# A place in SBUF for each token third, attention through the layers without a break, and another engine for the copied weights

## The edit

`xf` becomes three tensors, one for each third; the third one takes the place of `w3_raw` and `fold_sb` of the head stage. The wait for the store of the output before `xf` is written goes. The sets of `q`, `k` and `v` buffers go from three to two, loads being issued one job ahead and not two. The 52 attention steps of the later thirds take sections 0 to 51 without a break (before: sections 0 to 23 and 30 to 57). The transposed weights are copied from PSUM to `pt` by ScalarE in the layers, straight behind the exponentials; before, VectorE did it. On VectorE the sums `x_sum` of the next third move into the gate and val sections of the last group, and scores stand first in the first gate section of the second layer. On GpSimd the normalisation moves ahead of `out_lo` and `weight_sums` in the gate section of a layer's second group, and behind them a wait for `xs_split[P3]` is added in the first. In the head, `x_hi`, `x_lo` and the weights' splitting change slots, and one remainder goes from GpSimd to VectorE.

```diff
 def step_at(sec):
-    t = sec // PASS_SECTIONS + 1
-    n = STEPS_TO[t] + sec % PASS_SECTIONS if sec >= 0 and t < NPASS else NSTEP
-    return n if t < NPASS and n < STEPS_TO[t + 1] else None
+    return HEAD + sec if 0 <= sec < NSTEP - HEAD else None
 def set_of(j):
-    return j % 3
+    return j % 2
...
-        xf = sb(ctx, "xf", [P, KB * 2 * TP], F32)
+        xf = [sb(ctx, f"xf{t}", [P, KB * TP], F32) for t in range(2)]
+        with ExitStack() as early:
+            w3_raw = [sb(early, f"w3_raw{k}", [P, IB * P // 2], F32) for k in range(3)]
+            fold_sb = sb(early, "fold_sb", [P, DM], F32)
+        xf.append(sb(ctx, "xf2", [P, KB * TP], F32))
...
 # ScalarE
             def out_copy(n):
                 act.wait_ge(pv_done, n + 1)
-                if n >= STEPS_TO[2] and n in UNIT_FIRST:
-                    act.wait_ge(out_stored[unit_of(n) % HP], 16)
                 nc.scalar.copy(out_cols(n), pv_bank(n)[:, 0:rows_of(n)]).then_inc(x_ready, 1)
+            def turned_copy(n):
+                cols = pt_cols(n)
+                act.wait_ge(turned, n + 1)
+                wait(act, pv_done, n - 1)
+                nc.scalar.copy(cols(pt[n % 2]), cols(turn_bank(n))).then_inc(pt_done, 1)
...
                 if n is not None:
                     exponentials(n)
+                if m is not None:
+                    turned_copy(m)
...
-                        for j in (P1, P5, P3, P2, P6):
+                        for j in (P1, P5, P2, P3, P6, P7):
                             x_hi(inst, j)
...
 # VectorE (turned_copy(m) goes from every section)
                 if kind == "gate":
+                    if n is not None:
+                        score(n)
                     if g % GP == G1:
                         x_lo(inst - 1, P2)
+                        x_sum(inst - 1, P4)
                         x_lo(inst - 1, P3)
-                    if n is not None:
-                        score(n)
...
                     if more and g % GP == GP - 1:
                         x_sum(inst, P5)
+                        x_sum(inst, P7)
...                                     # val
+                    if more and g % GP == GP - 1:
+                        x_sum(inst, P6)
...                                     # pair0
-                    add_up(e, 0)
-                    add_up(e, 1)
-                    if more and g % GP == GP - 1:
-                        x_lo(inst, P5)
-                        x_sum(inst, P6)
-                    add_up(e, 2)
-                    add_up(e, 3)
+                    for k in range(4):
+                        add_up(e, k)
...
 # GpSimd, gate section
                     if first_of(g):
+                        pool.wait_ge(xs_split[P3], inst)
                         weight_sums(g + 1, 0)
+                        if n is not None:
+                            normalise(n)
                     elif first_of(g - 1):
                         plain_lo(g, 1)
                         sums_lo(g, 1)
+                        if n is not None:
+                            normalise(n)
                         out_lo(g - 1)
+                        weight_sums(g + 1, 0)
                     else:
                         sums_lo(g, 1)
-                    if more and not first_of(g):
-                        weight_sums(g + 1, 0)
-                    if n is not None:
-                        normalise(n)
+                        if more:
+                            weight_sums(g + 1, 0)
+                        if n is not None:
+                            normalise(n)
```

More of the change, by code:

```diff
@@ L134 @@
         PROJECTS.append((g_ - 1,))
-PASS_SECTIONS = len(SECTIONS) // NPASS
 def project_of(g):
@@ L148, in step_at @@
 def step_at(sec):
-    t = sec // PASS_SECTIONS + 1
-    n = STEPS_TO[t] + sec % PASS_SECTIONS if sec >= 0 and t < NPASS else NSTEP
-    return n if t < NPASS and n < STEPS_TO[t + 1] else None
+    return HEAD + sec if 0 <= sec < NSTEP - HEAD else None
 def section_of(j):
-    t = JOBS[j][0]
-    return (t - 1) * PASS_SECTIONS + FIRST[j] - STEPS_TO[t]
+    return FIRST[j] - HEAD
 def set_of(j):
-    return j % 3
+    return j % 2
 def before(j):
@@ L267, in build @@
         wq_lo = [sb(ctx, f"wq_lo{m}", [P, 7 * GW], F32R) for m in range(2)]
-        q_sb = [sb(ctx, f"q_sb{b}", [P, QC], F32) for b in range(3)]
-        k_sb = [sb(ctx, f"k_sb{b}", [P, KC], F32) for b in range(3)]
-        v_sb = [sb(ctx, f"v_sb{b}", [P, KC], F32) for b in range(3)]
+        q_sb = [sb(ctx, f"q_sb{b}", [P, QC], F32) for b in range(2)]
+        k_sb = [sb(ctx, f"k_sb{b}", [P, KC], F32) for b in range(2)]
+        v_sb = [sb(ctx, f"v_sb{b}", [P, KC], F32) for b in range(2)]
         bias = [sb(ctx, f"bias{b}", [P, 2 * KW], F32) for b in range(2)]
@@ L282, in build @@
         with ExitStack() as one:
-            fold_sb = sb(one, "fold_sb", [P, DM], F32)
             wo2_hi = sb(one, "wo2_hi", [P, IB * DM], F32R)
@@ L287, in build @@
             w3_lo = [sb(one, f"w3_lo{k}", [P, IB * P // 2], F32R) for k in range(4)]
-            w3_raw = [sb(one, f"w3_raw{k}", [P, IB * P // 2], F32) for k in range(3)]
         h_hi = [sb(ctx, f"h_hi{b}", [P, 4 * TH], F32R) for b in range(2)]
@@ L357, in out_cols @@
             third, hp, b, q0, _ = JOBS[j]
-            start = hp * 2 * TP + third % 2 * TP + b * S + q0 + i * P - third * TP
-            return xf[:, start:start + rows_of(n)]
+            start = hp * TP + b * S + q0 + i * P - third * TP
+            return xf[third][:, start:start + rows_of(n)]
         def w3_cols(hf):
@@ L365, in b_block @@
         def b_block(inst, kk, c):
-            tok = inst // 2 % 2 * TP + c * TH
-            return xf[:, :].rearrange("p (k t) -> p k t", k=KB)[:, 2 * kk:2 * kk + 2, tok:tok + TH]
+            whole = xf[inst // 2][:, :].rearrange("p (k t) -> p k t", k=KB)
+            return whole[:, 2 * kk:2 * kk + 2, c * TH:(c + 1) * TH]
         def pair_of(ap):
@@ L393, in piece, with acc_at @@
             return slice(PLACE[blk] * TH, (PLACE[blk] + 1) * TH)
-        def acc_cols(e, k):
+        def acc_at(e, k):
             c, o = O_TILES[k]
-            start = o * 2 * TP + PROJECTS[e][0] // GP % 2 * TP + c * TH
-            return slice(start, start + TH)
+            start = o * TP + c * TH
+            return xf[PROJECTS[e][0] // GP][:, start:start + TH]
         O_TILES = [(1, 0), (1, 1), (0, 0), (0, 1), (1, 2), (1, 3), (0, 2), (0, 3)]
@@ L498, in store_part @@
                 sp.wait_ge(acc_done, last + 1 + max(k for k, (_, part) in enumerate(O_TILES) if part == o))
-                start = o * 2 * TP + p % 2 * TP
-                sp.dma_start(out_v[:, o, p * TP:(p + 1) * TP], xf[:, start:start + TP]).then_inc(out_stored[o], 16)
+                sp.dma_start(out_v[:, o, p * TP:(p + 1) * TP], xf[p][:, o * TP:(o + 1) * TP]).then_inc(out_stored[o], 16)
             load_k(0)
@@ L514, in _ @@
             load_wo2(5)
-            load_k(2)
-            load_q(2)
             load_wo2(6)
@@ L520, in _ @@
             load_v(1)
-            load_v(2)
             load_bias(1)
             for s in range(SLOTS + 1):
-                for j in range(3, HEAD_JOBS + 2):
-                    if s == FIRST[j - 2]:
+                for j in range(2, HEAD_JOBS + 1):
+                    if s == FIRST[j - 1]:
                         load_k(j)
                         load_q(j)
-                    if s == FIRST[j - 2] + LAG_PV:
+                    if s == FIRST[j - 1] + LAG_PV:
                         load_v(j)
@@ L553, in _ @@
                     load_quad(g + 2, 0)
-                for j in range(HEAD_JOBS + 2, len(JOBS)):
-                    if sec == section_of(j - 2):
+                for j in range(HEAD_JOBS + 1, len(JOBS)):
+                    if sec == section_of(j - 1):
                         load_k(j)
                         load_q(j)
-                    if sec == section_of(j - 2) + 1:
+                    if sec == section_of(j - 1) + 1:
                         load_v(j)
@@ L571, in _ @@
                 start = (NPASS - 1) * TP + c * TH
-                sp.dma_start(out_v[:, o, start:start + TH], xf[:, acc_cols(len(PROJECTS) - 1, k)]
+                sp.dma_start(out_v[:, o, start:start + TH], acc_at(len(PROJECTS) - 1, k)
                              ).then_inc(out_stored[o], 16)
@@ L593, in scores @@
                 if n >= HEAD:
-                    drained = n in STEPS_TO
+                    drained = n == HEAD
                     pe.wait_ge(pt_done, n if drained else n - 1)
@@ L614, in turn @@
                 else:
-                    wait(pe, scored, n + 1 if n + 1 in STEPS_TO else n + 2)
+                    wait(pe, scored, min(n + 2, NSTEP))
                 for c in chunks_of(n):
@@ L843, in _ @@
                     nc.scalar.copy(w3_hi[hf % 4][:, :], w3_raw[hf % 3][:, :]).then_inc(w3_hi_done, 1)
+                if s == 19:
+                    x_hi(0, P1)
                 if s == 20:
-                    x_hi(0, P1)
-                if s == 22:
```

(46 more changed lines are left out.)

## The computation

```python
scores = scale * np.matmul(q, k.transpose(0, 1, 3, 2))
mask = (rel >= 0) & (rel < 128)
scores = np.where(mask, scores + bias[None], -1000000000.0)
attn = softmax(scores); attn_out = np.matmul(attn, v)
x = attn_out.transpose(0, 2, 1, 3).reshape(2304, 512)
x = (1 / (1 + np.exp(-(x @ w_gate))) * (x @ w_val)) @ w_out      # d_ff 1536
out = ((x @ w1) * (x @ w2) @ w3) @ w2_out                        # d_ff 1024
```

## Where the time went without the edit

| | before |
|---|---|
| median of three runs | 956.35 us |
| lowest, highest | 954.66, 957.21 us |
| profiled execution, its own time | 955.99 us |
| its span in the profile | 954.1 us |
| mean granted clock of TensorE | 0.987 |
| PE / DVE / ACT / POOL busy | 904.3 / 567.8 / 467.6 / 621.3 us |

### One profiled run, no edit

How to read it: one execution, slowest core, us unless ns; L and a number is a source line. 1 busy time by engine, 2 the same in 40 slices (tenths; PEclk the granted TensorE clock), 3 DMA queues, 4 the chain that set the end, 5 groups by cost and what they waited for, 6 DMA issues and landing times.

```text
span 954.1 us, 15522 instructions
## 1 busy us (share of the span) xinstructions
PE 904.3 (95%) x5336; PEld 808.0 (85%) x5336; DVE 567.8 (60%) x1286; ACT 467.6 (49%) x1023; POOL 621.3 (65%) x503
## 2 busy tenths in 40 slices
PE   6999989999998899899999998999989999999998
PEld 4666778898887799887898887888979999998998
DVE  5565646665566456856556657556665555576554
ACT  6666474465545443366554554635426344335330
POOL 4468487657672976838766663685765977755940
PEclk9999999999999999999999999999989999999999
DMA  7553422122211212232223212211123222122201
GB/s 239 161 167 125 137 84 105 41 96 75 83 64 41 91 67 78 77 115 65 93 85 101 71 57 79 86 52 45 46 81 109 76 67 67 67 67 65 69 23 66
DMA packets 46141, 80.76 MB, mean 85 GB/s; under 512 B 4208, under 2 KB 27376, under 8 KB 46064
## 3 DMA queue, kind: packets, MB, share of 16 engines
q1 hardware_dynamic: 45648, 79.32, 25.3%
q10 hardware_dynamic: 416, 0.46, 0.1%
HBM read 72.94 MB, written 6.82 MB: 84 GB/s over the span
## 4 chain that ended last, share of the span: by engine, by line
PE 78%; DVE 8%; issue 6%; POOL 5%; ACT 2%; DMA 1%; SPq 0%; DVEq 0%; ACTq 0%; POOLq 0%
PE quad_ps L582 13%; PE quad_ps L584 12%; PE quad_ps L583 12%; PE o_ps L582 10%; PE o_ps L584 9%; PE o_ps L583 9%; PE attn_ps L636 5%; PE attn_ps L604 2%; PE attn_ps L619 2%; PE quad_ps L619 2%; PE quad_ps L604 2%; POOL wo_lo L1234 2%; DVE xs_lo L973 1%; POOL wq_lo L1221 1%; DVE h_lo L1020 1%
## 5 line engine op out<-in xcount | busy, mean ns | idle before, releaser
L582 PE MATMUL quad_ps<-xs_hi,wq_hi 128*128 128x384 f32 x840 | 295.7, 352 | 3.6 <-DVE xs_lo L973 1.3
L584 PE MATMUL quad_ps<-xs_hi,wq_lo 128*128 128x384 f32 x840 | 283.6, 338 | 0.0
L583 PE MATMUL quad_ps<-xs_lo,wq_hi 128*128 128x384 f32 x840 | 283.4, 337 | 0.0
L1184 POOL TENSOR_TENSOR soft<-soft,recip 128x512 f32<-128x512 f32 (+2 forms) x80 | 72.9, 911 | 169.7 <-DVE recip L933 169.6
L582 PE MATMUL o_ps<-h_hi,wo_hi 128*128 128x384 f32 x480 | 169.5, 353 | 11.0 <-DVE xf L1031 9.2
L582 PEld LDWEIGHTS quad_ps<-xs_hi,wq_hi 128*128 128x128 f32 x840 | 159.3, 190 | 23.4 <-issue 15.9
L1221 POOL TENSOR_TENSOR wq_lo<-raw_q,wq_hi 128x768 fp32r<-128x768 f32 x60 | 110.5, 1842 | 86.8 <-ACT wq_hi L791 86.8
L583 PE MATMUL o_ps<-h_lo,wo_hi 128*128 128x384 f32 x480 | 163.1, 340 | 0.0
L584 PE MATMUL o_ps<-h_hi,wo_lo 128*128 128x384 f32 x480 | 162.9, 339 | 0.0
L583 PEld LDWEIGHTS quad_ps<-xs_lo,wq_hi 128*128 128x128 f32 x840 | 159.6, 190 | 0.0
L584 PEld LDWEIGHTS quad_ps<-xs_hi,wq_lo 128*128 128x128 f32 x840 | 159.2, 189 | 0.0
(11 more groups left out here) (62 smaller groups left out, 1399.5 us busy)
## 6 DMA issues: line engine op xcount, KB each, us to landing
raw_q<-w SPq DMA_DIRECT2D x24, 512.0 KB, 3.6
raw_q<-w_gate SPq DMA_DIRECT2D x18, 512.0 KB, 3.5
raw_q<-w_val SPq DMA_DIRECT2D x18, 512.0 KB, 4.6
wo_lo_raw<-w_out SPq DMA_DIRECT2D x18, 512.0 KB, 3.6
wo_lo_raw<-w_times_wout SPq DMA_DIRECT2D x12, 512.0 KB, 3.7
w_raw<-w3t SPq DMA_DIRECT2D x16, 256.0 KB, 3.1
outT<-xf SPq DMA_DIRECT2D x8, 384.0 KB, 3.6
q_sb<-qT SPq DMA_DIRECT2D x15, 192.0 KB, 3.9
```

The lines of the kernel that those rows point to most:

```text
L582: pe.matmul(out, lh, rh, start=start, stop=False, skip_group_check=onto)
L583: pe.matmul(out, lh, rl, start=False, stop=False, skip_group_check=onto)
L584: return pe.matmul(out, ll, rh, start=False, stop=stop, skip_group_check=onto)
L1184: nc.gpsimd.tensor_tensor(out=cols, in0=cols, in1=recip[0:rows, 2 * buf:2 * buf + 2].unsqueeze(2).to_broadcast([rows, 2, keys.stop - keys. ...
```

## Timing with the edit

Change in run time: -3.7%.

| | before | after |
|---|---|---|
| median | 956.78 us (4 runs, 954.66 to 960.87) | 922.14 us (4 runs, 921.50 to 923.10) |
| profiled execution, span | 954.1 us | 920.0 us |
| PE busy | 904.3 us | 891.7 us |
| span less PE busy | 49.8 us | 28.3 us |
| mean granted clock | 0.987 | 0.999 |

The ratio is 0.9634 (95% interval 0.96 to 0.9667): 34.6 us faster, where 19 were predicted, and outside the predicted range of 926 to 948. The span fell by 34.1 us: 21.5 us of idle time of TensorE, and 12.6 us of its busy time, though it runs the same 5,336 matmuls.

The account below looks back on a forecast made before the run. The prediction took TensorE to bound the layers, busy 904.3 of 954.1 us. About 27 us of waits won, less 3.5, 1.5 and 3 us given back, made net about 19 us: 937 us, range 926 to 948.

Parts of the forecast that it names:

- Its work stays the same, so the change can only win or lose the 50 us of idle time: TensorE in the layers: busy 904.3 of 954.1 us with unchanged work, so only its roughly 50 us of idleness can change.
- The net of the idle time, 27 us won less 8 given back: TensorE's waits: about 27 us removed, less 3.5, 1.5 and 3 us given back, net about 19 us.
- The normalisation ahead of GpSimd's remainder and sums, minus 12.4 us: Transposes wait in four stalls for GpSimd's normalisation, behind a 2.38 us remainder and four sums; going first saves 12.4 us.
- VectorE's additions at the changes of token third no longer interrupted, minus 7.9 us: Projection stalls of 3.4 and 4.5 us, where the next third's sums and remainders interrupt VectorE's additions, go: minus 7.9 us.
- Scores first, minus 6.3 us: Second layer's first section: transposes wait 6.3 us for VectorE's scores behind two remainders; putting scores first saves this.
- ScalarE's copy, priced as 3.5 and 1.5 us given back and at best 1.2 won: Copy of 0.7 us before splitting: costs 0.7 us in five places, half a microsecond in three last projections; may save 1.2.
- The slower outcome that the prediction also weighed: ScalarE's copy delays hidden values or weights in most of 52 sections: 36 us against 27, about 965 us; slower 0.05.
- Attention without a break, 3 us with hidden lateness of GpSimd: Some removed stalls hid GpSimd's lateness, and attention now also runs through a layer's end: 3 us given back.

## Looking back

### Why the prediction was right in kind and wrong in size

**The main cause.** The kernel became 34.6 us faster (956.78 to 922.14) mainly because a handful of long stalls of TensorE went, and most had been paid twice: by their length and by a low clock behind them. In the profiled executions TensorE's idle time fell by 21.5 us (49.8 to 28.3) and its busy time by 12.6 us (904.3 to 891.7), for the same matmuls: the granted clock rose from 0.987 to 0.999, worth 12.4 - 0.9 = 11.5 us. At each of five stalls of 3.3 to 4.5 us the clock had fallen to 1.2 GHz from 2.4 for more than 3 us, mostly while TensorE worked again. Filling five such stalls of the old kernel with 84 useless matmuls took away the five falls and made it 6.5 us faster, which shows that the clock's share is caused by the idleness itself.

**"Its work stays the same, so the change can only win or lose the 50 us of idle time": this step failed.** The count of matmuls is fixed, their time is not. The prediction has no term for the granted clock, although its mean of 0.987 stood in the table before: 1.3% of 954 us was there to be won, and nearly all of it was. With 11.5 us for it, the 19 us of the forecast would have been about 31.

**The net of the idle time, 27 us won less 8 given back: near, and in part by luck.** TensorE's idle time fell by 21.5 us where 19 were forecast. But the waits named in the 27 us lost only 21.8 us (10.7 for the normalisation, 6.9 for the additions, 3.6 for the scores, 0.6 for the copy), and the delays of weights and hidden values, priced at 5 us of the 8, came to 2.1. Both terms were too high, and the errors cancel.

**The normalisation ahead of GpSimd's remainder and sums, minus 12.4 us: right.** The wait fell from 12.4 to 1.7 us. With GpSimd's old order alone put back the kernel was 17.9 us slower: 12.6 us of idle time and 8.0 of busy time in the profiled run. It is the largest part.

**VectorE's additions at the changes of token third no longer interrupted, minus 7.9 us: right, nearly to the size.** The wait for additions fell from 9.2 to 2.3 us; with the next third's sums between the additions again the kernel was 8.3 us slower.

**Scores first, minus 6.3 us: sized high in the waits, low in the time.** At the two places of before 0.2 us is left, but the wait as a whole fell only to 2.7 us, for two new ones of up to 1.4 us came between 350 and 400 us. With the scores behind the two remainders again the kernel was 7.5 us slower, two falls of the clock included.

**ScalarE's copy, priced as 3.5 and 1.5 us given back and at best 1.2 won: the sign was wrong.** With the copy on VectorE again the kernel was 6.2 us slower. The prediction had read TensorE's matmul waits, where the copy stood with 1.2 us; the weight loads' waits had more of it, as the view of the copy's waiters in the kernel before shows (us, times):

```profile
PEld attn_ps L636: 6.1, 19
PE attn_ps L636: 1.2, 2
```

With VectorE copying, its additions came later as well (3.6 us of waits against 2.3), so how much of the 6.2 us is the copy itself stays open. The feared delays were small: the wait for split weights rose from 1.1 to 2.4 us and was 1.0 with the copy on VectorE; that for the remainder of a hidden value in the last projections was 0.8 us in one place, where the prediction had 1.5 in three, and it stood there with VectorE's copy too. The slower outcome that the prediction also weighed, 0.7 us lost in each of 52 sections and 965 us in the end, did not happen.

**Attention without a break, 3 us with hidden lateness of GpSimd: not separated.** With the next third's sums late, the kernel with the break in its attention was 4 us faster than the one without, 928.1 against 932.0 us. The unbroken attention brought no gain there; what it costs beside the early sums was not tried, nor whether the early sums can do without it.

The four parts, each put back alone, cost 17.9, 8.3, 7.5 and 6.2 us, 39.9 in sum against 34.6 for the whole; the break's 4 us stand on the other side. Each carries some 4 us of uncertainty, and by times instead of ratios they would be 19.5, 9.9, 7.4 and 7.0, so the agreement is fair and not more.

The head was changed as well, and the prediction had no term for it. In the profiled executions the layers' first product with a remainder began at 103.5 us where it had begun at 107.5, the fall of the clock at 73 us included. But kernels with the new head began it anywhere from 103.5 to 107.3 us. What the head's new order and the smaller number of buffers for keys and values are worth was not tested.

### What to carry to other kernels

When one engine bounds a kernel, do not sum its idle time alone: look at the granted clock in windows of a few microseconds behind each long wait, and price a long stall at its length plus what the clock takes behind it (here 1.7 us for most: 0.57 over 4 us). Before adding buffers, look at the order of the helper engine's queue; here one short operation behind 5 us of work that nobody awaited yet was half of the gain. And read the weight loads' waits beside the matmuls', for many short waits show only there (6.8 us in 20 places for VectorE's copy, against 1.7 in one); how much of them costs time, only a run can say.

The Trainium skill, "Perfetto Trace Analysis", section "Identifying the Most-Contended Engine", warns that matmul busy time is no good measure and names that of the weight loads. This case agrees in a small way: between the copy on ScalarE and the copy on VectorE the span grew by 5.9 us (920.0 to 925.9). The time without a matmul under way grew by 1.7 of these (28.3 to 30.0), the time without a weight load by 4.6 (920.0 - 798.6 = 121.4 to 925.9 - 799.9 = 126.0).

### What the hardware showed that I had not expected

- Whether a given stall has a fall of the clock behind it changes between kernels and runs. A wait of 3.1 us for the scores had none before the change (1.00 from 290 to 300 us) and one with the filled stalls (0.83 there); one of 2.2 us had a fall with the filled stalls, two of 2.8 and 2.7 us had one with the scores behind, and one of 1.7 us had one with VectorE's copy.
- The kernel before varied with it: of its fourteen runs on the chips of the experiments two had a mean clock of 0.987 and a span of 954.5 us, ten 0.981 to 0.984 and 955.7 to 958.4 us, two 0.980 and 958.7 and 959.0 us. The kernel after, at 0.998 to 1.000, stayed within 1.6 us (921.50 to 923.10).
- At the second change of third the clock fell while TensorE still stood: 0.51 from 702 to 708 us, with work only from 703.3 us on.
